# Gated layer: the copy of the first product into the other bank moved from ScalarE to VectorE

## What was changed

In the gated quads the seed of the next quad is no longer a ScalarE activation (Copy) issued behind the second sigmoid, but a VectorE copy issued behind `lo12` and ahead of `p2`. It waits for m1 of the next quad and for the second sigmoid of this one, which reads the bank it writes. The seeds made in hidden quads stay on ScalarE; 143 of 240 seeds move.

```diff
@@ ScalarE, gated_quad
                 hi_p1(Q)
                 sig2(Q)
-                if after is not None:
-                    seed(after)
                 if nxt and Q.q == Q.nq - 1:
                     x_hi(Q.g + 1, 5)
                 hi_p2(Q)
@@ VectorE
+            def seed(Q):
+                dve.wait_ge(m1_done, Q.s + 1)
+                dve.wait_ge(act21_done, Q.s)
+                x, _, y = banks(Q.s)
+                V.tensor_copy(y, x).then_inc(seeded, 1)
+
@@ VectorE, gated_quad
                 lo12(Q, 1 - Q.q % 2)
+                if Q.s + 1 < TOTAL:
+                    seed(quads[Q.s + 1])
                 p2(Q)
                 lo22(Q, 2 + Q.q % 2)
```

## What the kernel has to compute

```python
def _moe_ref(x, w_in, w_out):
    h = x @ w_in
    return (h - np.tanh(h)) @ w_out          # 256 -> 2048 -> 256, 12032 tokens

def _moe2_ref(x, w_gate, w_val, w_out):      # 256 -> 1536 -> 256
    gate = 1.0 / (1.0 + np.exp(-(x @ w_gate)))
    val = x @ w_val
    return (gate * val @ w_out)

def reference(q, k, v, tau, ...):
    x = attn(q, k, v, tau).reshape(B * S, D)  # B = 2, S = 6016, D = 256
    return _moe2_ref(_moe_ref(x, ...), ...)
```

## Where the time went without the edit

| | before |
|---|---|
| median of 3 runs | 2151.29 us (2151.13 to 2151.67) |
| the profiled execution, its time and span | 2151.89 us, 2150.1 us |
| TensorE matmuls busy | 2141.5 us (100%), granted clock full throughout |
| VectorE busy | 1411.1 us (66%) |
| ScalarE busy | 1294.1 us (60%) |
| `seed` on ScalarE (L900), 240 of them | 137.4 us, 573 ns mean |
| `p2` on VectorE (L1292), 144 of them | 100.5 us, 698 ns mean |
| chain of waits that ended last | TensorE 98% |

### One profiled run, no edit

How to read it: one execution, slowest core, us unless ns; L and a number is a source line. 1 busy time by engine, 2 the same in 40 slices (tenths; PEclk the granted TensorE clock), 3 DMA queues, 4 the chain that set the end, 5 groups by cost and what they waited for, 6 DMA issues and landing times.

```text
span 2150.1 us, 27748 instructions
## 1 busy us (share of the span) xinstructions
PE 2141.5 (100%) x9613; PEld 1804.1 (84%) x9613; DVE 1411.1 (66%) x2147; ACT 1294.1 (60%) x2205; POOL 314.5 (15%) x471
## 2 busy tenths in 40 slices
PE   9999999999999999999999999999999999999999
PEld 8888888888988888888898888888898888888888
DVE  7676666666766656666557777777776665666654
ACT  6766656665765555554557656656676555455554
POOL 0522121121660000000053000000067000000000
PEclk9999999999999999999999999999999999999999
DMA  8101211111111010110111101101111101010000
GB/s 318 45 26 50 69 50 66 53 57 64 45 62 40 1 40 1 40 37 1 64 40 52 40 1 40 40 1 37 57 47 62 36 4 40 1 40 32 6 20 18
DMA packets 58124, 93.54 MB, mean 44 GB/s; under 512 B 4480, under 2 KB 32640, under 8 KB 57984
## 3 DMA queue, kind: packets, MB, share of 16 engines
q1 hardware_dynamic: 56976, 89.41, 12.2%
q10 hardware_dynamic: 1008, 2.36, 0.3%
HBM read 67.11 MB, written 24.64 MB: 43 GB/s over the span
## 4 chain that ended last, share of the span: by engine, by line
PE 98%; DVE 1%; POOL 1%; ACT 1%; issue 0%; DMA 0%; ACTq 0%; DVEq 0%
PE ring L367 51%; PE acc L367 41%; PE acc L552 2%; PE ring L552 2%; PE ring L613 1%; POOL w L512 0%; DMA qk_raw<-k 0%; ACT w_raw L828 0%; DVE xp L1245 0%; ACT w L842 0%; POOL w_raw L501 0%; POOL w_raw L500 0%; DVE gp L1306 0%; PE ring L579 0%; POOL wo L520 0%
## 5 line engine op out<-in xcount | busy, mean ns | idle before, releaser
L367 PE MATMUL ring<-xp,w 128*128 128x512 f32 (+1 forms) x5040 | 1265.7, 387 | 0.4 <-DVE work L1260 0.3
L367 PEld LDWEIGHTS ring<-xp,w 128*128 128x128 f32 x5040 | 945.6, 188 | 179.0 <-DVE ring L1252 1.3
L367 PE MATMUL acc<-gp,wo 128*128 128x512 f32 (+1 forms) x4032 | 1031.8, 385 | 1.0 <-DVE gp L1306 0.5
L367 PEld LDWEIGHTS acc<-gp,wo 128*128 128x128 f32 x4032 | 756.5, 188 | 144.2 <-DVE gp L1306 1.3
L1260 DVE TENSOR_TENSOR work<-ring,work 128x512 f32<-128x512 f32 (+1 forms) x240 | 163.3, 680 | 253.3 <-PE ring L367 252.2
L975 ACT ACTIVATE gp<-work 128x512 fp32r<-128x512 f32 (+1 forms) x144 | 89.7, 623 | 318.4 <-DVE work L1286 318.4
L1252 DVE TENSOR_TENSOR ring<-ring,work 128x512 f32<-128x512 f32 (+1 forms) x240 | 165.1, 688 | 163.4 <-PE ring L367 161.7
L1306 DVE TENSOR_TENSOR gp<-work,gp 128x512 fp32r<-128x512 f32 (+1 forms) x240 | 166.9, 695 | 101.4 <-ACT gp L975 91.9
L1311 DVE TENSOR_TENSOR gp<-work,gp 128x512 fp32r<-128x512 f32 (+1 forms) x240 | 164.0, 683 | 102.4 <-ACT gp L983 102.4
L912 ACT ACTIVATE work<-ring 128x512 f32<-128x512 f32 (+1 forms) x96 | 56.6, 589 | 173.8 <-PE ring L367 173.8
L906 ACT ACTIVATE work<-ring 128x512 f32<-128x512 f32 (+1 forms) x240 | 140.6, 586 | 15.1 <-PE ring L367 14.5
(11 more groups left out here) (106 smaller groups left out, 1519.9 us busy)
## 6 DMA issues: line engine op xcount, KB each, us to landing
raw<-v_t SPq DMA_DIRECT2D x20, 512.0 KB, 5.1
x_kept<-out_sb SPq DMA_DIRECT2D x20, 512.0 KB, 3.0
raw<-x_kept SPq DMA_DIRECT2D x20, 512.0 KB, 5.0
out_t<-out_sb SPq DMA_DIRECT2D x20, 512.0 KB, 3.0
wo_raw<-w_out SPq DMA_DIRECT2D x28, 256.0 KB, 3.0
qk_raw<-q SPq DMA_DIRECT2D x25, 256.0 KB, 2.7
qk_raw<-k SPq DMA_DIRECT2D x24, 256.0 KB, 2.9
qk_raw<-q SPq DMA_DIRECT2D x14, 384.0 KB, 7.0
```

The lines of the kernel that those rows point to most:

```text
L367: ins = nc.tensor.matmul(out, w[c][a], x[c][d], start=first and n == 0, stop=last and n == len(terms) - 1, skip_group_check=True)
```

## Expected

TensorE, busy for all of the span, was taken to set the end. Last quads' 3.8 us and softmax quads' 2.1 us sum to 5.9 us lost; forecast 2157.0 us, range 2153.0 to 2161.5, slower 0.70.

## Measured

The edit hardly moved the run time (+0.26%).

| | before | after |
|---|---|---|
| median of 7 runs | 2151.60 us (2151.13 to 2152.07) | 2157.32 us (2157.06 to 2157.73) |
| the profiled execution, its time and span | 2151.89 us, 2150.1 us | 2157.32 us, 2155.5 us |
| VectorE busy | 1411.1 us | 1489.9 us |
| ScalarE busy | 1294.1 us | 1201.2 us |

The ratio is 1.0026 (95% interval 1.0017 to 1.0036): slower by 5.7 us. TensorE still sets the end and its clock is granted in full throughout; it waits more often.

The account below looks back on a forecast made before the run.

Parts of the forecast that it names:

- Nothing to gain: Whole kernel: TensorE is busy for all the span, so ScalarE's saving of 0.58 us a quad lies off the path.
- The price of the copy: VectorE in gated quads: the copy should take some 0.68 us, like gate times value, moving later work by about 0.65 us.
- strongest rival: Copy takes only 0.4 us, last quads lose 0.1 us, softmax quads 1 us in all: 2153.3 us; no separate chance.
- Steady quads: u4 moves from 1003.00 to 1003.65 and ends before its loads; about 125 of the 143 quads cost nothing.
- far rival: A copy that starts 0.2 us late holds up every quad; no total time or separate chance given.
- Last quads of the pairs: Last quad of each gated pair: 0.37 us of shift left, about 0.34 shows, times 11 pairs, 3.8 us.
- Softmax quads: Second batch's softmax, five quads with VectorE work before u4: one pays 0.65 us, four 0.37 each, 2.1 us.
- First gated pair of each batch: No term of its own in the prediction, which gave losses only for last quads and softmax quads.

## Looking back

### Why the prediction was right, and where its terms were off

The forecast was a loss of about 5.9 us, and 5.7 us was measured. The main cause is the one forecast: VectorE works in order, so its new copy of 0.69 us pushes back everything queued behind it, up to the sum that TensorE's product m7 accumulates onto (`u4`). Where that sum had less slack than the push, TensorE waits; elsewhere nothing is lost. That the total came so close is partly luck: two of its terms were off in opposite directions, and a third place of loss was not foreseen. With ScalarE making the copy in 41 chosen quads and VectorE in the other 102, the kernel took 2151.39 us, as before the change (2151.6 us).

**Nothing to gain.** The forecast said that ScalarE's saving lies off the path. ScalarE's busy time fell by 92.9 us and none of that came back, since TensorE had been busy for all of the span. One small wait did go, worth 0.38 us, by way of GpSimd (under the first gated pairs, below).

**The price of the copy.** It was taken as 0.68 us from a neighbouring VectorE operation; it measured 0.692 us. The strongest rival, a copy of 0.4 us that would have led to 2153.3 us, fell with that. The Trainium skill, page "VectorE: DVE Perf Modes", section "Why PSUM operands drop a tier", says that an operand in PSUM caps fp32 work at the plain rate; the trace agrees, since the copy with one operand took as long as the sum with two (692 ns beside 693 ns, medians).

**Steady quads.** They were forecast to cost nothing, and they do: the sum moved 0.57 us later (0.65 was forecast) against the loads that wait for it and still ended 0.34 us ahead of them. The far rival, in which the copy itself comes late in every quad, did not happen: the loads waited for the copy 6 times in 143. The forecast took the time at which the copy is needed from the right loads but gave them a wrong reason: it is m6 that waits for the copy, and m6 accumulates onto the bank that the copy reads; the product that accumulates onto the copy, m2, comes after it.

**Last quads of the pairs: right place, size too large.** The failing step is "of which about 0.34 shows: times 11 pairs, 3.8 us". The forecast held that in the last quad of each pair 0.37 us of the shift is left and 0.34 us of it becomes lost time. (By its own rows 0.37 less the slack of 0.08 is 0.29; the 0.34 takes in another 0.05 us between the end of the sum and the loads, which the trace has, 955.69 to 955.74, and the forecast does not give.) The wait did show as 0.34 us, but most pairs lost only 0.21 us, 2.14 us in all; with the copy on ScalarE in those eleven quads alone the kernel gained 2.40 us, and with one unrelated remainder moved behind the sum, and all copies still on VectorE, 2.12 us. A wait of the weight loads is not yet a wait of the matmuls. Six loads behind such a wait take 1.23 us where six otherwise take 1.32, so 0.09 us is caught up, and about 0.04 us of idle time lies between two groups of loads anyway (in the changed kernel's trace the loads from 1004.63 to 1006.63 us were followed by loads at 1006.67): 0.34 - 0.09 - 0.04 = 0.21.

**Softmax quads: size too small.** 2.1 us was forecast, with 0.65 us in the quad that waited already and a guess of 0.37 us each in four others. The quads lost 2.62 us by the trace, and moving the copy back to ScalarE in eight of them gave 2.42 us. The program has such small VectorE work in six quads, not five, and the quads behind five of them lost time. The one that waited already lost 0.60 us, near the 0.65 forecast; the others lost 0.61, 0.39, 0.21 and 0.75 us. The guess left out two things. In the quads that lost 0.61 and 0.75 us the copy itself came late as well: the loads waited 0.26 and 0.19 us for it. And in the last of them there is a path by way of ScalarE: the softmax's exponentials stand in its queue behind the rounding of gate times value, so they came later, the next sigmoid started 0.51 us later measured from `c22`, VectorE's second addition of m5, in its quad (751.83 against 750.91 us before, 754.31 against 752.88 after), and the loads of the next quad's first product, m1, waited 0.50 us for it.

**First gated pair of each batch: missed.** These quads were counted among the free ones and lost 0.77 us by the trace; with their copies back on ScalarE together with those of the last quads and of the softmax quads, the kernel gained 1.11 us more than those two kinds gave by themselves. There GpSimd prepares weights, and VectorE operations that read two operands from SBUF often run long: in the kernel after, gate times value took 0.77 to 0.89 us in the 14 cases in which a GpSimd instruction ran at the same time, and 0.61 to 0.68 us in the other 130. Timeline of VectorE (L1310 is `lo12`, the remainder of the first result; L1256 is the copy, L1296 is gate times value), of GpSimd and of the weight loads in such a quad, after the change:

```profile
624.63 1.02 DVE L1310 TENSOR_TENSOR gp<-work,gp 128x512 fp32r<-128x512 f32 x1 [0.70 <-ACT gp L975]
625.58 0.69 DVE L1256 COPY ring<-ring 128x512 f32<-128x512 f32 x1
626.18 0.89 DVE L1296 TENSOR_TENSOR work<-work 128x512 f32<-128x512 f32 x1
```

```profile
624.64 0.47 POOL L501 TENSOR_TENSOR w_raw<-w_raw 128x128 f32<-128x128 f32 x1
625.19 0.79 POOL L503 TENSOR_TENSOR w_raw<-w_raw 128x128 f32<-128x128 f32 x1
626.06 0.47 POOL L505 TENSOR_TENSOR w_raw<-w_raw 128x128 f32<-128x128 f32 x1
```

```profile
626.32 1.22 PEld L367 LDWEIGHTS ring<-xp,w 128*128 128x128 f32 x6 [0.21 <-DVE ring L1256]
...
629.12 1.22 PEld L367 LDWEIGHTS ring<-xp,w 128*128 128x128 f32 x6 [0.21 <-DVE ring L1250]
```

`lo12` took 1.02 us (in this quad of the kernel before it took 0.69), the copy started late, and m6, which needs the copy, and then m7 waited 0.21 us each. That GpSimd is what lengthens these operations rests on such overlaps; no run took GpSimd's work away. The Trainium skill, page "SBUF — State Buffer", section "Who interferes with whom", says that a VectorE instruction with two inputs in SBUF contends with a GpSimd instruction that reads SBUF. The trace agrees: the copy between them, whose operands are both in PSUM, kept its 0.69 us.

The 0.77 us is what is left of a larger loss, since one wait of the first batch's pair went away. The lines of VectorE, GpSimd and the weight loads, in the kernel before and then after (at this point the kernel after is 0.25 us ahead, by the start of c22):

```profile
595.76 0.95 DVE L1292 TENSOR_TENSOR work<-work 128x512 f32<-128x512 f32 x1
596.12 0.91 POOL L501 TENSOR_TENSOR w_raw<-w_raw 128x128 f32<-128x128 f32 x1
600.84 0.53 PEld L367 LDWEIGHTS acc<-gp,wo 128*128 128x128 f32 x3 [0.55 <-issue]
```

```profile
595.50 0.69 DVE L1256 COPY ring<-ring 128x512 f32<-128x512 f32 x1
595.87 0.46 POOL L501 TENSOR_TENSOR w_raw<-w_raw 128x128 f32<-128x128 f32 x1
600.28 0.64 PEld L367 LDWEIGHTS acc<-gp,wo 128*128 128x128 f32 x3
```

The profile names no releaser for the wait of 0.55 us ("issue"); in the program these loads wait for ScalarE to evacuate TensorE's accumulator. Before, gate times value ran beside GpSimd's operation, which took 0.91 us. After, the copy stood in that place, and GpSimd's operation took 0.46 us. ScalarE's rounding of these weights waits for GpSimd, and that evacuation is queued behind the rounding; it ended at 600.16 us instead of 600.72, the loads no longer waited for it, and c22 came 0.38 us earlier against the kernel before. In the run with the first pairs' copies on ScalarE again, GpSimd's operation took 0.91 us and the loads waited 0.55 us as before.

The sum came out nearly right because the last quads were put some 1.6 us too high, while the softmax quads and the first pairs were put 0.5 and 0.8 us too low. Added to the 2151.29 us of the kernel before, 5.9 us make 2157.2; the forecast put down 2157.0.

### What to carry to other kernels

Here work moved off an engine with idle time gained nothing, since TensorE was always busy; what it cost was decided by the queue that it joined. Take the slack between the last queued result and TensorE's use of it, not for the steady quad alone but for each kind of quad that has extra work in that queue, and count the loss only there. A move that pays can be limited to the quads with slack, and an operation that can wait is better queued behind the one that TensorE waits for.

### What the runs showed of the hardware

A wait of 0.34 us that the weight loads showed cost 0.21 us of time: a load starts about 0.22 us before its matmul (952.24 and 952.46 us in the kernel before), and behind the wait six loads took 1.23 us instead of 1.32. A copy from PSUM to PSUM of 128x512 took 692 ns on VectorE, and 582 ns (median) in the ScalarE line of the kernel before. Beside a GpSimd instruction gate times value, with both operands in SBUF, took 0.77 to 0.89 us, and 0.61 to 0.68 us otherwise; a GpSimd operation on 128x128 took 0.91 us beside it and 0.46 us beside the copy between PSUM banks.
